# Token sums moved to VectorE, GpSimd's weight sums put later, down groups spread, and unread products in two waits

## The edit

- A new function `keep_busy(n)` on TensorE multiplies the identity with itself n times into `out_ps[4]`, a bank that nobody reads before it is overwritten. It runs 4 times ahead of the wait for the routing tables, 12 times between that wait and the first gathered tile's transpose, 28 times ahead of the gated layer's first wait.
- All four token sums of pair 0 are VectorE's: T1, T2, then the first half of `val`, then T3, T4N. The splits of p6 and p5 come ahead of the second half of `val`, that of p7 right behind it instead of in step 1. The waits on `xs_sums` count from pair 1 now.
- A semaphore `gathers_over` is raised by GpSimd once the last gather has landed; VectorE waits for it before it writes `xs`.
- `weight_sums(n + 2)` runs behind `val[:,1]` of step n instead of ahead of `w5`.
- In steps with a transpose one down group follows the transposes instead of two, none follows p7 and one follows p3.

```diff
             pool.wait_ge(xg_in, end * 16 + 48)
+            pool.sem_inc(gathers_over)
...
-                pool.wait_ge(xs_sums, 4 * p - 1)
+                pool.wait_ge(xs_sums, 4 * p - 3)
...
             def second_half(p):
-                if p == 0:
-                    pool.wait_ge(xs_dve, SUB // 2)
-                    pool.wait_ge(xs_act, SUB // 2)
                 g_.tensor_tensor(xs[:, T3], xs[:, B22], xs[:, B12], ALU.subtract).then_inc(xs_sums, 1)
-                if p == 0:
-                    pool.wait_ge(first_sums, 2)
-                else:
-                    pool.wait_ge(xs_sums, 4 * p)
+                pool.wait_ge(xs_sums, 4 * p - 2)
...
-            second_half(0)
             weight_sums(2)
             for n in range(1, STEPS2):
                 p, f = pair_of(n)
-                if n + 2 < STEPS2:
-                    weight_sums(n + 2)
                 pool.wait_ge(u2_ready, n)
...
                 g_.tensor_tensor(val[:, 1], u3[:], p5_sb[:], ALU.add).then_inc(val2_ready, 1)
+                if n + 2 < STEPS2:
+                    weight_sums(n + 2)
...
+            dve.wait_ge(gathers_over, 1)
             take_first(1)
...
             v_.tensor_tensor(xs[:, T1], xs[:, B12], xs[:, B11], ALU.subtract).then_inc(first_sums, 1)
+            dve.wait_ge(first_sums, 1)
+            v_.tensor_tensor(xs[:, T2], xs[:, B22], xs[:, T1], ALU.subtract).then_inc(first_sums, 1)
             dve.wait_ge(plain_sig, 1)
             dve.wait_ge(plain_done[1], 1)
             v_.tensor_tensor(val[:, 0], sig[:, 0], prod[1][:, 0:HB], ALU.mult).then_inc(plain_h, 1)
-            dve.wait_ge(first_sums, 1)
-            v_.tensor_tensor(xs[:, T2], xs[:, B22], xs[:, T1], ALU.subtract).then_inc(first_sums, 1)
+            v_.tensor_tensor(xs[:, T3], xs[:, B22], xs[:, B12], ALU.subtract).then_inc(first_sums, 1)
+            dve.wait_ge(first_sums, 2)
+            v_.tensor_tensor(xs[:, T4N], xs[:, B21], xs[:, T2], ALU.subtract).then_inc(first_sums, 1)
             x_low(0, "p6")
+            x_low(0, "p5")
...
             v_.tensor_tensor(val[:, 1], sig[:, 1], prod[1][:, 0:HB], ALU.mult).then_inc(h_mult_ready, 1)
-            x_low(0, "p5")
+            x_low(0, "p7")
...
-                if g == 1:
-                    x_low(0, "p7")
...
+            def keep_busy(n):
+                for _ in range(n):
+                    mm(out_ps[4][:, 0:P], ident[:], ident[:], start=True, stop=True)
...
+            keep_busy(BUSY_TABLE)
             pe.wait_ge(tables_ready, 3)
+            keep_busy(BUSY_GATHER)
             transpose_x(0)
...
+            keep_busy(BUSY_SCATTER)
             pe.wait_ge(ab_ready, 2)
...
                         transpose_x2(p + 1, new_u, one)
-                        next_down()
                         next_down()
...
-                        next_down()
+                        if not (new_u is not None and name == "p7"):
+                            next_down()
```

More of the change, by code:

```diff
@@ L73, in x_turn @@
     return len(SUM_ORDER) + (p - 1) * len(ORDER2) + ORDER2.index(name) + 1
+BUSY_TABLE, BUSY_GATHER, BUSY_SCATTER = 4, 12, 28
 FIRST_TILES = 2
@@ L306, in build_program @@
         ab_sums = sem("ab_sums")
+        gathers_over = sem("gathers_over")
         ab_hi_ready = sem("ab_hi_ready")
@@ L823, in x_high @@
                     act.wait_ge(first_sums, at - T1 + 1)
-                elif at in (T1, T2):
-                    act.wait_ge(xs_sums, 4 * p - 2 + at - T1 + 1)
-                elif at in (T3, T4N):
-                    act.wait_ge(xs_sums, 4 * p + at - T3 + 1)
+                elif p == 0:
+                    act.wait_ge(first_sums, 2 + at - T3 + 1)
+                elif at in (T1, T2, T3, T4N):
+                    act.wait_ge(xs_sums, 4 * (p - 1) + at - T1 + 1)
                 else:
```

## The program it belongs to

```
attention: 4 batches, 8 heads, 576 positions, 64 a head; 4 heads see 32 positions back,
           4 heads every fourth of 128 positions back         -> x [2304, 512]
routing:   tokens with x @ w_skip > 0 go to the best of 8 experts,
           x += gate * (relu(x @ w1[e]) @ w2[e])               (w1 512 x 1024)
gated:     out = (sigmoid(x @ w_gate) * (x @ w_val)) @ w_out   (512 -> 1536 -> 512)
```

## The kernel as it stood

| | |
|---|---|
| median of 3 runs | 780.81 us (778.92 to 782.15) |
| the profiled execution | 780.93 us, its span 779.2 us |
| TensorE matmul busy | 713.0 us, 92% of the span |
| TensorE weight load | 652.1 us, 84% |
| VectorE | 460.5 us, 59% |
| ScalarE | 336.2 us, 43% |
| GpSimd | 338.0 us, 43% |
| mean granted TensorE clock | 0.962 |

### Its profile

The page is one execution under the profiler, slowest core; times in us unless marked ns, Lnnn a source line. Parts: engine busy times, 40 slices in busy tenths (PEclk is TensorE's granted clock), DMA queues, the critical chain, the costliest instruction groups (busy, mean ns, idle before and its releaser), DMA issues.

```text
span 779.2 us, 14003 instructions
## 1 busy us (share of the span) xinstructions
PE 713.0 (92%) x4384; PEld 652.1 (84%) x4385; DVE 460.5 (59%) x1110; ACT 336.2 (43%) x639; POOL 338.0 (43%) x355
## 2 busy tenths in 40 slices
PE   5978899359999999588999999999999999999997
PEld 5978896249999999477989899898989989999996
DVE  5856775646552457475555568755556686565562
ACT  3866785223232234252344436443343545433433
POOL 5202200124322325156444498554456975556521
PEclk9988999759999999799999999999999999999999
DMA  9893568427764494321111103311011013111102
GB/s 246 263 301 88 196 216 286 177 77 257 271 249 155 154 344 155 131 93 32 50 44 39 55 28 132 112 55 55 28 55 55 27 55 113 51 55 41 41 1 82
DMA packets 45718, 94.78 MB, mean 122 GB/s; under 512 B 6948, under 2 KB 18212, under 8 KB 44512
## 3 DMA queue, kind: packets, MB, share of 16 engines
q1 hardware_dynamic: 43664, 90.22, 34.6%
q0 software_dynamic: 2000, 3.91, 1.4%
HBM read 84.43 MB, written 12.32 MB: 124 GB/s over the span
## 4 chain that ended last, share of the span: by engine, by line
PE 72%; DVE 11%; DMA 6%; issue 6%; POOL 2%; SPq 2%; ACT 1%; DVEq 0%; ACTq 0%; POOLq 0%
PE H_ps L1373 9%; PE prod L1409 9%; PE prod L1404 9%; PE prod L1405 9%; PE out_ps L1432 6%; PE out_ps L1433 6%; PE out_ps L1431 6%; DMA x_rows<-xo 4%; PE S_ps L1269 3%; PE Y_ps L1384 2%; PE Y_ps L1386 2%; PE Y_ps L1385 2%; PE O_ps L1286 2%; DVE xs_lo L1146 2%; DVE sig L1235 1%
## 5 line engine op out<-in xcount | busy, mean ns | idle before, releaser
L1404 PE MATMUL prod<-xs_hi,ab_hi 128*128 128x384 f32 x490 | 167.1, 341 | 5.6 <-DVE sig L1235 2.4
L1405 PE MATMUL prod<-xs_hi,ab_lo 128*128 128x384 f32 x490 | 166.2, 339 | 0.0
L1409 PE MATMUL prod<-xs_lo,ab_hi 128*128 128x384 f32 x490 | 126.8, 339 | 2.8 <-DVE xs_lo L1146 2.8
L1404 PEld LDWEIGHTS prod<-xs_hi,ab_hi 128*128 128x128 f32 x490 | 92.5, 189 | 17.9 <-DVE sig L1235 4.2
L1405 PEld LDWEIGHTS prod<-xs_hi,ab_lo 128*128 128x128 f32 x490 | 92.2, 188 | 8.9
L1409 PEld LDWEIGHTS prod<-xs_lo,ab_hi 128*128 128x128 f32 x490 | 89.3, 188 | 3.7 <-DVE xs_lo L1146 3.7
L1433 PE MATMUL out_ps<-o_hi,h_lo 128*128 128x512 f32 x216 | 85.9, 398 | 0.0
L1432 PE MATMUL out_ps<-o_lo,h_hi 128*128 128x512 f32 x216 | 85.8, 397 | 0.0
L1431 PE MATMUL out_ps<-o_hi,h_hi 128*128 128x512 f32 x216 | 85.7, 397 | 0.0
L1373 PEld LDWEIGHTS H_ps<-xgT,w_sb 128*128 128x128 f32 x704 | 81.8, 195 | 2.4 <-DVE xgT L1085 1.6
L1373 PE MATMUL H_ps<-xgT,w_sb 128*128 128x128 f32 x704 | 82.1, 279 | 1.2 <-DVE xgT L1085 1.2
(11 more groups left out here) (190 smaller groups left out, 1393.9 us busy)
## 6 DMA issues: line engine op xcount, KB each, us to landing
w_sb<-w_dram SPq DMA_DIRECT2D x32, 512.0 KB, 6.0
w_raw<-w_dram SPq DMA_DIRECT2D x32, 512.0 KB, 7.1
ab<-gv_dram SPq DMA_DIRECT2D x36, 384.0 KB, 2.9
x_rows<-xo SPq DMA_DIRECT2D x96, 48.0 KB, 3.3
v_raw<-v_dram SPq DMA_DIRECT2D x3, 1536.0 KB, 7.5
ab<-gv_dram SPq DMA_DIRECT2D x36, 128.0 KB, 3.0
xb<-x_rows SPq DMA_DIRECT2D x18, 256.0 KB, 4.6
out_dram<-o_sb SPq DMA_DIRECT2D x18, 256.0 KB, 2.0
```

Of the source, the lines that this page charges most:

```text
L1404: mm(dst[:, 0:HB], ab_hi[at][:, w, c], xs_hi[:, x - 1, c], start=(c == 0), stop=False)
L1405: mm(dst[:, 0:HB], ab_lo[at][:, w, c], xs_hi[:, x - 1, c], start=False, stop=False)
L1409: last = mm(dst[:, 0:HB], ab_hi[at][:, w, c], xs_lo[:, x - 1, c], start=False, stop=(c == 1))
```

## On the chip

New time over old: 0.9909, so faster.

Over 20 executions of each kernel the median is 775.94 us (771.38 to 782.28) after the change and 783.47 us (778.92 to 788.69) before; the ratio is 0.9909 with a 95% interval of 0.9885 to 0.9933. That is 7.1 us of the 780.9 us that the prediction started from, where 7.6 were forecast: faster by more than 0.5% over the whole interval, and inside the predicted range. The profiled execution of the changed kernel took 776.49 us, its span 774.8 us.

A forecast was written before the change was run, and what follows sets the result against it. It took GpSimd's order in step 1, ahead of `sig`, and other TensorE holes and low clock as the bound; 0 + 3.4 + 1.7 + 0.5 + 1.3 + 0.7 = 7.6 us off 780.93 gives 773.3 us, range 769.5 to 777.5.

The forecast's parts named there:

- The forecast case: Whole kernel: 7.6 us saved, 773.3 us, own range 771.5 to 775, given 50%.
- Part 2: First Strassen step: GpSimd's new order lets `w` and `sig` come earlier, 3.4 us saved, bounds 2.0 and 3.7.
- part 1: Start of last stage: first pair's sums on VectorE; last plain product 1.0 us later, p6 unchanged, 0 net.
- Part 3: Behind the 2.08 us hole of step 1: the clock no longer falls, 1.7 us saved, bounds 0 and 1.7.
- Part 4: Table and gather wait: identity products raise the first routed tile's clock, 0.5 us saved, at most 0.9.
- The cap of 0.9 us: First routed tile: most a full clock can save, since its down product needs `hT_lo`, whatever TensorE does.
- Part 5: Scatter wait: 28 identity products keep the clock for the plain products, 1.3 us saved, middle of 0 and 2.6.
- the second rival: The clock falls again behind both filled waits, so identity products bring nothing: 775.1 us, 20%.
- the prediction's own signs of being wrong: ScalarE's weight copy waiting in ordinary steps, clock down behind identity products, or GpSimd's sums lengthening a pair's turn.
- Part 6: The 12 steps with a transpose: moved down groups cover `sums_low`, net 0.7 us saved, bounds -2 and +3.
- The rival of the collisions in the turns: Where a pair ends: moved weight sums collide with VectorE, about 1 us a turn, 775.3 us, 10%.
- Weight sums too late: Later steps: weight sums behind `val` delay ScalarE's L818 and the `p5_sb` copy, 786 us, 3%.
- the 6.4 of 6.5 us: Later steps: four weight sums use at worst 6.4 of the 6.5 us between `val` and ScalarE's copy.

The follow-up runs named there:

- the last experiment: T3 and T4N put ahead of the weight sums in one step of the first two pairs, against the best kernel found: 770.17 us against 768.89.

## Afterwards

### Why the prediction came out

**The forecast case held by its total** (7.1 us against 7.6), and so did parts 1 to 3 together: 5.1 us forecast, 5.09 measured from T1 to the first transpose among the steps. Their mechanisms were there. Which part brings how much of it was booked wrongly, and for parts 4 and 5 the total is luck as far as the runs can tell.

- **Part 2, GpSimd's order, 3.4 us: measured 3.27.** But the reason was half of it. The prediction said that GpSimd's order ends the wait, and booked part 1 at 0. With the weight sums ahead again `w` is still in time; what they cost there is VectorE's time, in collisions. With T3 and T4N back on GpSimd the loss is T2's collision. Each undoing costs 2.2 us with the clock's part, and each alone gives 2.9. The sentence that failed is part 1's "The delay and the saving cancel up to here; I take 0", taken as the worth of that move: it is so only on the condition that GpSimd is silent, which part 2 brings about. The steps up to p6 came out as written (last plain product 1.0 us later, -0.28 us in sum).
- **`sums_low` (L1137) was mis-sized inside part 2**: 1.3 us taken, 2.00 measured, since it meets `w` and `val` on GpSimd. p1 came 7.88 us behind p6, not 7.7.
- **Part 3, the clock behind the hole, 1.7 us: measured 1.54.** The stretch up to the first transpose of the steps is 13.26 and 14.22 us with the hole, and 11.70 to 11.74 in all twelve profiles without. That a wait brings the clock down is borne out by the waits of 2.23 and 3.02 us in the two undoing runs, with 0.68 and 0.67 behind them; behind the wait of 1.5 us ahead of the last plain product it stayed at 1.00 (343.27 to 347.20 us in the changed kernel).
- **Part 4, 0.5 us: no gain to be seen with 12 products.** Over seven profiles with them the first tile took 8.75 to 10.17 us, without them 9.03 and 10.23. To the first `Y_ps` product it is 9.75 us at the mean with them and 9.82 without; with more products it is 8.29 to 8.33, five times in five. The step that failed is "I take half": around or behind the holes of 1.9 to 3.1 and 1.4 to 1.7 us on the two sides of the transposes the clock fell again, in all seven. The cap of 0.9 us holds only against the one profile that it was drawn from.
- **Part 5, 1.3 us: an average of two outcomes.** From the first plain product to T1 it takes 7.4 us at full clock and 9.4 to 9.9 with the clock down. With 28 products the clock was full in 5 profiles of 7, without in 1 of 2, with more products in 5 of 5. Five of 7 against 1 of 2 doesn't show that the 28 products bring it. By the times all identity products together are worth 1.8 us (against the run without) or 2.4 (against the kernel before), where 0.5 + 1.3 was forecast; each of these has an uncertainty as large as itself, so that they agree is no confirmation. The profiled execution of the changed kernel is one with the clock down in both places, the mechanism of the second rival and one of the prediction's own signs of being wrong; yet at 776.49 us it lies within 0.6 us of the median, so the times can't tell that rival from the forecast.
- **Part 6, 0.7 us: measured 0.80 for all steps behind, from two terms.** The place of the down groups is worth 1.3 to 1.6. The wait for ScalarE's copy was foreseen at 0.26 us a step; it is 0.28 by the two places of the down groups (12.30 and 12.02 us a step). Against it stand 0.1 to 0.5 us from the moved weight sums, which the prediction had at 0.
- **The rival of the collisions in the turns** was real as a mechanism, but netted out: 0.55 us a turn gained at `xs_lo`, and waits for `u` and `sig` of 0.29 and 0.26 us two steps earlier. From the first transpose of the steps to the turn's product it is 122.58 us with the old down groups, 122.40 in the kernel before and 122.70 in that kernel with identity products alone. "I count the new meetings against the old ones, 0" held to within what the profiles tell apart, and its 1 us a turn didn't come.
- **Weight sums too late**: never. ScalarE's weight copy didn't wait for GpSimd in any step of the changed kernel. The cover is wider than the 6.4 of 6.5 us: in a plain step the four sums run from 451.40 to 454.94 us, 3.5 us in all, and the copy starts at 458.49. It is thin only ahead of a turn, where they meet VectorE's splits and end at 482.48 with the copy at 482.82; and it is used up where two token sums (4.4 us) go ahead of them, with the 1.97 us of the last experiment.

**The best kernel found** is the changed one with two down groups behind the transposes and one behind p3, more identity products, and the first half of `val` early: 769.04 and 768.89 us in two series of six, ratios 0.982 and 0.9836, another 0.7 to 0.9% under the changed kernel. Of that the down groups carry 3.4 us by the profile, and the early `val` 0.76.

### What to carry to other kernels

Where VectorE and GpSimd both have long operations with two inputs in SBUF, cost a moved operation by what runs beside it in its new place, and cost two such moves together: here each alone gave 2.9 us and both 5.1, not 5.8. Measure to a point behind the last stretch whose clock the move can shift: up to p1 of step 2 the same runs seemed to say 1.3 and 3.5. Work put into a wait to hold the clock has to reach into the small holes behind the wait as well: the first tile took 7.41 us in five profiles of five with it, and 8.75 to 10.17 us in seven of seven where only the wait was filled. When one waiting place is relieved with filler from another (a down group), look at both ends of the gap: the group taken from behind the transposes cost 0.28 us a step, and taking it from behind p1 instead cost nothing.

### What was not expected of the hardware

- The clock isn't decided by the program alone. The same kernel had the stretch from the first plain product to T1 in 7.42 and in 9.62 us, and with the same products ahead of it the first tile took 8.75 to 10.17 us. Between its fastest and slowest execution there are 11 us, of which the first of these accounts for 2.2.
- The collision is not symmetric. What is issued first goes at its own pace (T1 0.96 us, with GpSimd's T3 starting 0.04 us behind it and taking 2.57), and what is issued second pays (T2 2.44 us). A small GpSimd sum doubles from 0.73 to 1.45 us between VectorE's operations.
- A hole of 2.08 us had the product behind it at half clock at once (0.69 us) in one profile and at full clock (0.44) in the other; in both the stretch behind it was slow. Behind the waits of 2.23 and 3.02 us the first matmul was at full clock too (0.44) and the clock fell within the next 1.5 us. And behind 7.19 us without products the transposes were at half clock, but the plain product behind them, 4.0 us after the first transpose, was at full clock.
